# First batch's squares on ScalarE, its maximum and weight chunks in another order, and both pairs' last expert tiles scored together

**Profiler page.** One profiled execution on the slowest core, in us unless ns is written; L12 is line 12 of the kernel. 1 busy time (PEld: TensorE's weight loads), 2 busy tenths in 40 slices (PEclk: granted clock), 3 DMA queues, 4 the chain that ended last, 5 costly groups with the idle time before them and its releaser, 6 DMA issues.

```text
span 554.2 us, 12305 instructions
## 1 busy us (share of the span) xinstructions
PE 535.8 (97%) x5042; PEld 477.9 (86%) x5042; DVE 335.0 (60%) x687; ACT 266.2 (48%) x684; POOL 231.8 (42%) x285
## 2 busy tenths in 40 slices
PE   7888798999999999999999999999999999999997
PEld 6778698999768999999867999999976899999765
DVE  4699958832468983941458895673246875630551
ACT  5866453322674643423475463332267463322574
POOL 7678546330445652431144555233044564230250
PEclk9999889999999999999999999999999999999999
DMA  8992102200003112111002220100000200000002
GB/s 297 350 338 83 45 0 77 78 22 13 2 1 94 49 66 77 34 45 33 1 2 65 68 77 1 33 2 1 1 2 1 85 2 1 1 2 1 1 1 86
DMA packets 8935, 29.62 MB, mean 53 GB/s; under 512 B 1200, under 2 KB 1200, under 8 KB 8880
## 3 DMA queue, kind: packets, MB, share of 16 engines
q1 hardware_dynamic: 6256, 24.12, 13.7%
q10 hardware_dynamic: 2624, 4.72, 2.7%
HBM read 24.12 MB, written 4.72 MB: 52 GB/s over the span
## 4 chain that ended last, share of the span: by engine, by line
PE 83%; DVE 8%; ACT 4%; POOL 2%; issue 1%; DMA 1%; DVEq 0%; POOLq 0%; ACTq 0%
PE MM L560 21%; PE MM L561 20%; PE MM L562 20%; PE OA L721 4%; PE TR L700 3%; PE SC L672 3%; PE OA L548 3%; PE SC L517 2%; PE TR L533 2%; PE MM L666 2%; DVE ring L1163 1%; ACT c_prob L903 1%; DVE wk_lo L1319 1%; POOL prob L1359 1%; PE SC L676 1%
## 5 line engine op out<-in xcount | busy, mean ns | idle before, releaser
L1388 POOL TENSOR_TENSOR k_lo<-ring,k_hi 128x288 fp32r<-128x288 f32 x64 | 54.7, 857 | 78.3 <-ACT k_hi L884 78.2
L1416 POOL TENSOR_SCALAR c_prob<-c_prob,c_inv,gates 128x512 f32<-128x512 f32 (+3 forms) x64 | 38.7, 612 | 109.4 <-DVE c_inv L1251 109.4
L560 PE MATMUL MM<-k_hi,wv_hi 128*128 128x288 f32 x256 | 77.5, 303 | 4.1 <-POOL k_lo L1388 4.1
L560 PE MATMUL MM<-act_hi,wk_hi 128*128 128x288 f32 x256 | 77.6, 303 | 2.5 <-ACT ring L897 2.4
L561 PE MATMUL MM<-k_lo,wv_hi 128*128 128x288 f32 x256 | 76.7, 300 | 0.0
L562 PE MATMUL MM<-k_hi,wv_lo 128*128 128x288 f32 x256 | 76.5, 299 | 0.0
L561 PE MATMUL MM<-act_lo,wk_hi 128*128 128x288 f32 x256 | 75.4, 294 | 0.0
L562 PE MATMUL MM<-act_hi,wk_lo 128*128 128x288 f32 x256 | 75.2, 294 | 0.0
L1183 DVE RECIPROCAL gate_r<-gate_r 128x288 f32<-128x288 f32 x32 | 62.5, 1953 | 1.1
L1138 DVE SCALAR_TENSOR_TENSOR mix<-xT,one_less,mix 128x288 f32<-128x288 f32 x64 | 49.9, 781 | 7.8 <-ACT mix L997 6.8
L560 PEld LDWEIGHTS MM<-k_hi,wv_hi 128*128 128x128 f32 x256 | 49.2, 192 | 4.8 <-POOL k_lo L1388 4.6
(11 more groups left out here) (182 smaller groups left out, 1373.7 us busy)
## 6 DMA issues: line engine op xcount, KB each, us to landing
qkT<-in_qk SPq DMA_DIRECT2D x16, 591.5 KB, 4.0
vn<-in_v SPq DMA_DIRECT2D x16, 432.0 KB, 4.3
out_x<-c_prob ACTq DMA_DIRECT2D x16, 224.0 KB, 2.3
raw_wk_lo<-in_w_k SPq DMA_DIRECT2D x4, 512.0 KB, 16.7
raw_wv_lo<-in_w_v SPq DMA_DIRECT2D x4, 512.0 KB, 18.0
raw_wr_lo<-in_w_r SPq DMA_DIRECT2D x2, 512.0 KB, 8.1
out_x<-c_prob ACTq DMA_DIRECT2D x4, 256.0 KB, 2.0
raw_cv_lo<-in_c_v SPq DMA_DIRECT2D x1, 520.0 KB, 17.1
```

The costliest lines, as they stand in the source:

```text
L560: nc.tensor.matmul(dst, w2[0], x2[0], start=first, stop=False)
L1388: nc.gpsimd.tensor_tensor(lo, ring[:, ITEM[u] % RING, :], hi.bitcast(fp32), ALU.subtract)\
L1416: nc.gpsimd.tensor_scalar(prob_tile(u), prob_tile(u), c_inv[:, u:u + 1], gate, ALU.mult, ALU.mult).then_inc(c_prob, 1)
```

**Old kernel.**

- time, median of 3 runs: 555.89 us (555.57 to 556.65)
- profiled execution: 556.03 us, span 554.2 us
- PE busy: 535.8 us (97%)
- DVE busy: 335.0 us (60%)
- ACT busy: 266.2 us (48%)
- POOL busy: 231.8 us (42%)
- mean granted clock of PE: 0.99

**Reference program.**

```python
# 1: attention, window 32, half of the heads dilated by 4
attn = softmax(where(mask, q @ k.T / 8, -1e9));  x = attn @ v          # 576 x 512
# 2: feed-forward
xk = mu_k * x + (1 - mu_k) * x_prev;  xr = mu_r * x + (1 - mu_r) * x_prev
k = maximum(xk @ w_k, 0);  x = sigmoid(xr @ w_r) * ((k * k) @ w_v)     # 1024 wide inside
# 3: four causal experts, head size 64, top 2 of 4
for e in range(4):
    a = softmax(causal(x @ wq[e] @ (x @ wk[e]).T / 8))
    out += gate[:, e] * (a @ (x @ wv[e]) @ wo[e])
```

**Change tried.** In batch 0 and its first half, ScalarE squares the `k` units itself, directly behind its Relu, and VectorE skips them. Weight chunk 3 is split at step 2 instead of ahead of the loop, and the later chunks and pieces move by a step or more. In stage 3 the last tiles of both pairs are neighbours in the order and are scored by one group of matmuls: the first pair's experts write diagonal quarters of the array, the second pair's the other two. The second area is scored a step earlier than its place would give, ScalarE's exponentials of tile 1 come ahead of the last projection's copy, and the second pair's last tile is attended into 64 columns of its own behind the first pair's, and copied out with them.

```diff
-    HI_STEP = [None] * 5 + [1, 1, 2, 3, 5, 13, 14, 15, 16]
-    LO_STEP = [None] * 4 + [0, 1, 2, 5, 7, 9, 16, 17, 18, 19]
+    HI_STEP = [None] * 5 + [1, 1, 2, 4, 6, 13, 14, 15, 16]
+    LO_STEP = [None] * 3 + [2, 4, 0, 6, 5, 8, 9, 16, 17, 18, 19]
...
-    TILES = [(0, 3), (0, 2), (0, 4), (0, 1), (0, 0), (1, 3), (1, 4), (1, 2), (1, 1), (1, 0)]
+    TILES = [(0, 3), (0, 2), (0, 4), (1, 4), (0, 1), (0, 0), (1, 3), (1, 2), (1, 1), (1, 0)]
+    BOTH_LAST = (TILES.index((0, NT - 1)), TILES.index((1, NT - 1)))
+    FIRST_PAIR_DONE = max(k for k, (pair, _) in enumerate(TILES) if pair == 0)
+    YW = S + LAST
...
-    FIRST_STEP = [x[0] for x in PIECE[0:2 * KT]] + [5, 6, 8, 10, 11, 13, 15, 16]
+    FIRST_STEP = [x[0] for x in PIECE[0:2 * KT]] + [5, 7, 8, 11, 12, 13, 15, 16]
...
+    def squared_by_act(b, u):
+        return b == 0 and UNIT[u][0] == 0
...
+        def last_side(pair, h):
+            return h if pair == 0 else 1 - h
...
-            if i == NT - 1:
+            if k == BOTH_LAST[0]:
+                pe.wait_ge(c_exp, b * UNITS + TILE_UNITS[BOTH_LAST[1] - 2].stop)
                 cut = i * TC
-                both = scores_in(k)
                 for lo, hi in ((0, cut), (cut, S)):
-                    for h in range(2):
-                        nc.tensor.matmul(both[own(h), lo:hi], c_kq[own(h), 2 * pair + 1, cut:S],
-                                         c_kq[own(h), 2 * pair, lo:hi], start=True, stop=hi <= cut)
-                last = nc.tensor.matmul(both[:, cut:S], ident2[:, :, :].rearrange("p w n -> p (w n)"),
-                                        causal[0:m, 0:m], start=False, stop=True)
+                    for x in range(EP):
+                        for h in range(2):
+                            nc.tensor.matmul(scores_in(BOTH_LAST[x])[own(last_side(x, h)), lo:hi],
+                                             c_kq[own(h), 2 * x + 1, cut:S], c_kq[own(h), 2 * x, lo:hi],
+                                             start=True, stop=hi <= cut)
+                for x, one in enumerate((ident2, ident2_up)):
+                    last = nc.tensor.matmul(scores_in(BOTH_LAST[x])[:, cut:S],
+                                            one.rearrange("p w n -> p (w n)"),
+                                            causal[own(x), own(x)], start=False, stop=True)
+                    if x == 0:
+                        last.then_inc(c_scored, 1)
...
-                if 0 < k < PAIR_TILES - 2:
+                if 0 < k < PAIR_TILES - 2 and k + 2 != BOTH_LAST[1]:
                     pe_scores(pe, b, k + 2)
...
-                    nc.scalar.activation(ring[:, ITEM[u] % RING, :], src, ACT.Relu)\
-                        .then_inc(mm_out[u % 2], 1)
+                    slot = ring[:, ITEM[u] % RING, :]
+                    nc.scalar.activation(slot, src, ACT.Relu).then_inc(mm_out[u % 2], 1)
+                    if squared_by_act(b, u):
+
+                        act_.wait_ge(mm_out[u % 2], b * (MMS // 2) + u // 2 + 2)
+                        nc.scalar.activation(slot, slot, ACT.Square).then_inc(squared, 1)
...
             for what, n in PROJECTIONS:
+                if (what, n) == ("kq", 4 * EP - 1):
+                    for u in TILE_UNITS[1]:
+                        act_c_exp(act_, b, u)
                 act_projection(act_, b, what, n)
...
-            for u in TILE_UNITS[1]:
-                act_c_exp(act_, b, u)
...
+            if what == "k" and squared_by_act(b, u):
+                return
...
             dve_chunk(dve, 2)
-            dve_chunk(dve, 3)
```

More of the change, by code:

```diff
@@ L49, in build @@
     TC = 128
-    LAST = S - TC * (NT - 1)
+    LAST_AT = TC * (NT - 1)
+    LAST = S - LAST_AT
     SIZE = [TC] * (NT - 1) + [LAST]
-    assert 2 * LAST == TC
+    assert 2 * LAST == TC and LAST == HEAD_DIM
     EP = E // 2
@@ L295, in build @@
         assert 4 * S <= KT * S
-        y_raw = at("y_raw", [128, S], fp32, EP * S)
+        y_raw = at("y_raw", [128, YW], fp32, EP * S)
         c_kq = at("c_kq", [128, 2 * EP, S], fp32, 2 * K2)
@@ L706, in probs_turned @@
             if TILES[k][1] == NT - 1:
-                return cpT[k % 2][0:SIZE[j], j * TC + h * LAST:j * TC + (h + 1) * LAST]
+                at_ = j * TC + last_side(TILES[k][0], h) * LAST
+                return cpT[k % 2][0:SIZE[j], at_:at_ + LAST]
             return cpT[k % 2][0:SIZE[j], h * S + j * TC:h * S + (j + 1) * TC]
@@ L714, in pe_attend @@
             pe.wait_ge(c_turned_out, b * UNITS + TILE_UNITS[k].stop)
-            if k == NT:
+            if k == FIRST_PAIR_DONE + 1:
                 pe.wait_ge(y_raw_out, b + 1)
+            at_ = S if k == BOTH_LAST[1] else i * TC
             for j in range(i + 1):
@@ L720, in pe_attend @@
                     e = 2 * pair + h
-                    last = nc.tensor.matmul(OA[own(h), i * TC:i * TC + m], cv[0:SIZE[j], j, e * D:(e + 1) * D],
+                    last = nc.tensor.matmul(OA[own(h), at_:at_ + m], cv[0:SIZE[j], j, e * D:(e + 1) * D],
                                             probs_turned(k, h, j), start=(j == 0), stop=(j == i))
@@ L919, in act_y_raw @@
         def act_y_raw(act_, b):
-            act_.wait_ge(c_attended, b * PAIR_TILES + NT)
-            nc.scalar.activation(y_raw[:, :], OA[:, 0:S], ACT.Copy).then_inc(y_raw_out, 1)
+            act_.wait_ge(c_attended, b * PAIR_TILES + FIRST_PAIR_DONE + 1)
+            nc.scalar.activation(y_raw[:, :], OA[:, 0:YW], ACT.Copy).then_inc(y_raw_out, 1)
         def act_y_hi(act_, b, pair):
@@ L927, in act_y_hi @@
                 act_.wait_ge(y_raw_out, b + 1)
-                nc.scalar.activation(k2[0][:, 0:S], y_raw[:, :], ACT.Copy).then_inc(y_hi, 1)
+                nc.scalar.activation(k2[0][:, 0:S], y_raw[:, 0:S], ACT.Copy)
+                nc.scalar.activation(k2[0][:, S + LAST_AT:2 * S], y_raw[:, S:YW], ACT.Copy).then_inc(y_hi, 1)
                 return
             act_.wait_ge(c_attended, (b + 1) * PAIR_TILES)
-            nc.scalar.activation(k2[0][:, S:2 * S], OA[:, 0:S], ACT.Copy).then_inc(y_hi, 1)
+            nc.scalar.activation(k2[0][:, S:S + LAST_AT], OA[:, 0:LAST_AT], ACT.Copy).then_inc(y_hi, 1)
         def act_projection(act_, b, what, n):
@@ L963, in act_experts @@
                         act_c_exp(act_, b, u)
-                        if (k, u) == (NT, TILE_UNITS[k + 2][0]):
+                        if (k, u) == (FIRST_PAIR_DONE + 1, TILE_UNITS[k + 2][0]):
                             act_y_raw(act_, b)
@@ L1234, in dve_gates_end @@
             for h in range(2):
-                one_each = g_exp[0:LAST, NT - 1, :].rearrange("r (p h) -> r p h", h=2)[:, :, h]
+                one_each = g_exp[0:LAST, NT - 1, h:E - h:E - 1 - 2 * h]
                 step(nc.vector.tensor_tensor(gates_last[h * LAST:(h + 1) * LAST, :], one_each,
@@ L1260, in dve_y_lo @@
             if pair == 0:
-                last = nc.vector.tensor_tensor(k2[0][:, EP * S:(EP + 1) * S], y_raw[:, :], hi[:, 0:S],
-                                               ALU.subtract)
-            else:
-                last = nc.vector.tensor_tensor(k2[0][:, (EP + 1) * S:(EP + 2) * S], OA[:, 0:S], hi[:, S:2 * S],
-                                               ALU.subtract)
+                nc.vector.tensor_tensor(k2[0][:, EP * S:(EP + 1) * S], y_raw[:, 0:S], hi[:, 0:S], ALU.subtract)
+                last = nc.vector.tensor_tensor(k2[0][:, (EP + 1) * S + LAST_AT:(EP + 2) * S], y_raw[:, S:YW],
+                                               hi[:, S + LAST_AT:2 * S], ALU.subtract)
+            else:
+                dve.wait_ge(y_lo, b * EP + 1)
+                last = nc.vector.tensor_tensor(k2[0][:, (EP + 1) * S:(EP + 1) * S + LAST_AT], OA[:, 0:LAST_AT],
+                                               hi[:, S:S + LAST_AT], ALU.subtract)
             last.then_inc(y_lo, 1)
```

**After the run.** The edit saved 0.79% of the run time.

| | before | changed |
|---|---|---|
| time, median of 6 runs each | 556.21 us (555.30 to 557.67) | 551.75 us (551.30 to 552.55) |
| ratio, 95% interval | | 0.9921 (0.9910 to 0.9933) |
| profiled execution, span | 556.03 us, 554.2 us | 551.50 us, 549.7 us |
| PE busy | 535.8 us | 531.8 us |
| DVE / ACT / POOL busy | 335.0 / 266.2 / 231.8 us | 331.8 / 270.2 / 229.8 us |

The kernel is faster by 0.8%, 4.5 us. Lines of the changed kernel's code are numbered anew: L568 to L570 are the three passes of a product (560 to 562 before), L680 the last tiles' scores (666), L719 the turns (700), L742 the attending (721), L1192 the squares (1163), L1210 the gate addition (1181), L1212 the gate reciprocal (1183), L1419 GpSimd's low parts (1388), L1447 its scaling (1416), L1456 its weight chunks (1425).

The account below looks back on a forecast made before the run. TensorE was taken to bound the kernel at 97% busy, but VectorE's queue to set the pace between 33.5 and 72 us. 555.9 - 6.5 (first batch) - 2.4 (merged tiles) = 547.0 us, range 543.5 to 551.5.

Parts of the forecast that it names:

- The main cause of the gain: First batch, 33.5 to 72 us: VectorE's queue sets the pace; moving eight squares, 7.44 us, to ScalarE removes most idle time.
- The term of 6.5 us for the first batch: First batch: 6.5 us gain counted, out of a ceiling of 8.5 us from idle time and clock.
- 2 us that the clock would give back: 68 to 73 us: 23 matmuls took 5.0 us, need 3.1 at full clock, so about 2 us returns.
- a discount of 2: First batch: 6.5 us counted of the 8.5 us ceiling, because the balance is tight and ScalarE waits in order.
- The order of the maximum and the chunks: First batch: the first pair's maximum overtakes one weight chunk; with the squares moved, most of 6.5 us idle should go.
- the 2.4 us of idle time near 42 us: First batch: the first of TensorE's two idle gaps, 2.4 of 6.5 us; most of the idle time should go.
- the prediction's own balance: First batch without the squares: VectorE has about 29 us of work beside TensorE's 30 at full clock.
- The merged last tiles: Expert stage: merging pairs saves about 1.0 us a batch, counted as 0.6 because of waits, 2.4 us in all.
- the wait behind them: Expert stage: turns behind the first last tile start only when GpSimd has scaled it; TensorE arriving earlier waits, already 0.25 us idle.
- The way to the other side: ScalarE's squares queue behind its exponential wait, idle time only moves, merged tiles add 1 us a batch: 558 us; slower 0.04.

**Why the prediction was right in its direction and wrong in its size.**

The forecast was 547.0 us (543.5 to 551.5), from 555.9 less 6.5 us in the first batch and 2.4 us from the merged tiles. Measured were 551.75 us against 556.21. The gain is the first batch's, because VectorE no longer squares there; the merged tiles brought nothing.

- **The main cause of the gain** was named rightly: in the first batch VectorE's queue paced TensorE, and taking eight squares (7.44 us) from it brings it in. With the squares on ScalarE and nothing else changed, the kernel took 551.74 us where the kernel before took 556.46, ratio 0.9918, as large a gain as the whole change's 0.9921. TensorE's wait for the low parts between 56 and 68 us fell from 4.1 to 1.7 us, and the half-clock stretch behind it, 23 matmuls in 5.0 us, was gone at 40 in 5.0 us.
- **The term of 6.5 us for the first batch** was mis-sized: with the squares on ScalarE and the new order of maximum and weight chunks, and the experts as before, the kernel took 551.31 us against 555.81, 4.5 us less. The forecast took 6.5 us of idle time and 2 us that the clock would give back, less a discount of 2. It left out that the new order makes a wait of its own: TensorE stands 1.9 us for a low weight chunk that GpSimd now makes later. In the changed kernel the clock fell behind that wait, to 0.61 for 3 us (13 matmuls where 25 fit at full clock) and 0.82 in the next 3. Where the same wait was followed by no fall, in the kernel with the squares and the new order but the old experts, TensorE's way to the first expert stage was 6.9 us shorter than before (103.69 us against 110.59), and 5.4 us in the changed kernel (105.20). That trace had a half-clock stretch earlier, at 28 to 33.5 us, so its time as a whole gained nothing from it. Why the clock falls in one trace and not in another is open.
- **The order of the maximum and the chunks** was expected to remove the 2.4 us of idle time near 42 us. It did, but the time did not follow: 551.31 us with the new order and 551.74 with the old, both with the squares on ScalarE (ratios 0.9923 and 0.9918, each within the other's interval). Moving the late chunk's low part to VectorE made the kernel 553.27 us, no better: VectorE then comes later to the maximum, and TensorE waits 3.4 us for low parts. That fits the prediction's own balance, 29 us of VectorE's work beside 30 of TensorE's, which is tight.
- **The merged last tiles** were to bring 0.6 us a batch, 2.4 in all. This step failed: with only the new tile order and the merged scoring, and the first batch as before, the kernel took 555.86 us against 555.81, ratio 1.0009. The matmuls did what was said (both tiles in 1.27 us, 2.50 when scored apart), and the wait behind them was foreseen in kind: 1.23 us saved become 0.57 a batch, since the turns of the third and the last tile wait 0.45 and 0.15 us for GpSimd's scaling. Two things were left out. The new tile order itself lengthens the stage: with the last tiles scored apart it lasts 21.14 us against 20.70 before, so net only 0.13 us of 20.70 remain. In this order ScalarE's copy of the first pair's sums (0.72 us now, 640 columns) falls between the exponentials of the last tile but one, and the turns behind it come later; that this copy is the reason is read from the trace and wasn't tested apart. And the unchanged dense part of batches 1 and 2 grew by 0.5 us each.
- **That growth** is a late maximum: with VectorE's gate work moved behind the next batch's maximum, TensorE's waits of 0.50 us vanish, batches 1 and 2 are 0.62 us shorter each, and the changed kernel takes 549.76 us. What makes the maximum late is read from the traces: GpSimd's low part now starts 0.07 us ahead of VectorE's gate addition, which then takes 0.91 us instead of 0.30. The same 0.9 us additions are in the kernel with only the experts changed and not in the one with only the first batch changed.
- **The way to the other side** that was named, squares stuck behind ScalarE's wait for the exponential, came only in part. The last square (56.14 us in the changed kernel) is done before that wait. But a high part of `k` does stand behind it: with the squares alone ScalarE stands 2.73 us for VectorE's maximum, and TensorE then waits 1.7 us. It is what is left of the wait before (4.35 and 3.6 us), so it limited the gain and did not turn it round.

What stays open: when the clock falls behind a short wait, why the change to the experts shifts the two engines by 0.07 us in the first place, and how much of the 0.44 us that the order costs is the copy's.

**What to carry to other kernels.**

Where a queue paces the matmul engine only in one stretch, unloading it pays, but gaps that hang on the same queues can't simply be added up: close one and see what the next one is released by. When an engine that works in order waits for the slow queue, everything behind that wait is late too, even work that doesn't need its result. A merge that shortens the leading engine's work in a latency-bound stage pays only as far as the tile behind it is ready, and the reordering that makes the merge possible has a price of its own, which is best measured with the merge undone. Look at stretches that the change doesn't touch: here a shift of less than a tenth of a microsecond between two engines came with half a microsecond more in each of two such stretches.

**What the runs showed of the hardware.**

A VectorE addition of a scalar to 128x288 fp32 values in SBUF takes 0.30 us alone or when it starts together with a GpSimd subtraction (which then takes 0.97 instead of 0.81). It takes 0.90 to 0.93 us when GpSimd has started 0.03 to 0.07 us ahead, as in batches 1 and 2 of the changed kernel, of the one with only the experts changed and of the one with the last tiles scored apart. The kernel before has the same in batch 3, where GpSimd starts 0.07 us ahead and the addition takes 0.91 us. So one of the two keeps its pace, and the other one is held back. By the Trainium skill, "GPSIMD Engine Reference", section "Specifications", GpSimd's SBUF interfaces are shared with VectorE, with contention for VectorE's instructions in a two-port mode or with two SBUF inputs. The traces agree that the two engines hold each other up, at the prices above; in which mode the addition ran, no run here shows. VectorE's squares, two-input instructions, took between 0.44 and 2.16 us for the same 288 columns in the first batch of the kernel before; the slowest started at 53.05 us, inside a GpSimd weight chunk from 52.52 to 54.89 us. ScalarE's square of the same size takes 0.44 to 0.45 us each of the eight times.

TensorE's granted clock did not follow the length of a gap alone: with the squares alone there were gaps of 2.4 and 1.7 us and the clock stayed at 1.00, while the changed kernel fell to 0.61 behind 1.9 us, and the kernel with only the first batch changed stayed at 1.00 behind the same 1.9 us. The first batch of the kernel before, run again with only the experts changed, had 0.80 in 68 to 73 us where the kernel before had 0.53 with the same waits of 4.1 us, so the length of a half-clock stretch also varies from run to run.
